# Windowed attention in steps of two units instead of one, in a fused attention and expert kernel

## The chip, the cores and the metric

The kernel runs on one core of one Trainium2 chip. The metric is the device time in microseconds (us). Of the core's engines, TensorE (PE in the profile; its weight loads are PEld) multiplies and transposes, ScalarE (ACT) does exponentials and copies, VectorE (DVE) does reductions, masks and copies, GpSimd (POOL) does small work and indirect transfers, and SyncE (SP) issues loads. Each engine runs its own list of instructions in order; they wait for each other on semaphores alone.

## The reference

Three stages follow each other. First attention with a window of 128 keys and 4 sink keys, on 4 batches of 8 heads, 768 positions, head size 64:

```python
scores = scale * np.matmul(q, k.transpose(0, 1, 3, 2))
is_sink = pos[None, :] < int(n_sink)
rel = pos[:, None] - pos[None, :]
in_window = (rel >= 0) & (rel < int(window))
scores = np.where(is_sink | in_window, scores, -1000000000.0)
scores = scores - np.max(scores, axis=-1, keepdims=True)
a = np.exp(scores)
a = a / (np.sum(a, axis=-1, keepdims=True) + 1e-09)
return np.matmul(a, v)
```

Its rows (3072 x 512) go through a mixture of 8 experts, each row through the one with the largest logit (`argmax(x @ w_gate + modality_bias)`), `gate_w * (relu(x @ w1[e]) @ w2[e])`, and last through a maxout: `max(max(x @ w1, x @ w2), x @ w3) @ w_out`. All in float32.

## The kernel before

A **unit** is one tile of 128 queries of one pair of heads. There are 16 head pairs of 6 tiles, so 96 units, numbered n, tile t = n % 6. A unit with t = 0 looks at 128 keys, t = 1 at 256, and t = 2 to 5 at 264 (8 sink keys among them). Four pairs are one batch b of 24 units, and c is the unit's place in it. Lines are those of the profile.

The engines pass a unit on like this, in float32:
- PE `scores` (L512): for each head, queries against keys, with 64 rows of the array (contraction over the head size). The two heads use different row halves.
- DVE `mask` (L1095): scale, mask and row minimum, per head, into `masked` (2 buffers).
- ACT `exps` (L827): exponential per head with its row sum, into `probs`.
- PE `turn_probs` (L524): 128x128 transposes, 4 of them (2 for t = 0), into a PSUM bank.
- ACT `keep_pT` (L835): one copy of that bank to `pT`.
- DVE `turn_sinks` (L1103) and POOL `spread_sinks` (L433): the sink columns, for t >= 2. PE `sinks` (L543) multiplies them first into bank 6.
- PE `values` (L554): `pT` against the values, with 64 columns of the array per head, added up in bank 6.
- DVE copies bank 6 to `oT` (L1135); PE `to_row` (L531) turns it and adds the gate logits, into bank 5; DVE `keep_rows` (L1116, L1119) scales that into `parts` and `x_rows`.

The order is written out by hand. In turn n of its loop PE does turn_probs(n+1), to_row(n-2), sinks(n), scores(n+3), values(n). ACT does exps(n+2) and then keep_pT(n+1). DVE does turn_sinks(n+1), every third turn `add_up` (row sums and reciprocals), keep_rows(n-2), mask(n+3), and then waits for values(n) and copies oT. 

The routing of batch b-1 is spread over the turns of batch b: DVE `route` at c = 1 to 8, PE `ranks` (L565 to L570) at c = 9, `place_read` and `place_write` on DVE at c = 9 and 10, `star_*` (which expert is loaded first) at c = 11 to 13 of the last batch, and at c = 12 to 17 POOL `scatter` (L441), an indirect write of 128 rows each. When the attention ends, POOL loads the first two tiles of sorted rows (L456), PE turns them (`turn_x`, L581) and multiplies them by the first expert's weights (L643), which SP has been loading since `star_ready`. From there the rest runs (experts, then maxout); the change does not touch it.

## Time and profile before

| | us |
|---|---|
| median of 3 runs (lowest, highest) | 977.6 (977.02, 978.31) |
| the profiled execution | 978.24 |
| its span in the profile | 976.6 |
| TensorE busy, of the span | 945.5 (97%), 5140 instructions |
| TensorE weight loads busy | 747.8 (77%) |
| VectorE busy | 402.3 (41%) |
| ScalarE busy | 313.4 (32%) |
| GpSimd busy | 95.6 (10%) |

The trace is of one execution; its times are from the start of the span. The profile's first rows on the attention end about 224 us into the span, and the rest, some 750 us, is experts and maxout. Matmuls are pipelined: the end of one is modelled, and the next begins before it. So the beginnings of the rows are read, and the differences between them. A row with a count (x4) merges instructions of one kind; its first number is the start of the first, its second the length from there to the end of the last. "[0.17 <-issue]" says that the engine was idle for 0.17 us before it and that nothing in the profile released it.

### The profile page before, as it was taken

The page shows a single profiled execution, that of the slowest core. Times are in us where ns is not written, and L with a number is a line of the kernel's source. Part 1 is how long each engine was busy: PE and PEld are TensorE (multiplying, and loading weights), DVE is VectorE, ACT ScalarE, POOL GpSimd, SP SyncE. Part 2 cuts the span into 40 slices and gives each one's busy share as a digit, 9 for nine tenths or more (in the row PEclk, how much of TensorE's full clock was granted, in tenths as well). Part 3 has the DMA queues.
Part 4 walks back from the last instruction along what each step waited for, and adds up shares of the span by engine and source line. Part 5 has one row for each costly group of instructions (what it writes and reads, how often), then busy time and mean ns, then how long its engine had stood idle before and what let it go on. Part 6 is the DMA issues. An engine that isn't in the chain of part 4 may idle for free.

```text
span 976.6 us, 15554 instructions
## 1 busy us (share of the span) xinstructions
PE 945.5 (97%) x5140; PEld 747.8 (77%) x5140; DVE 402.3 (41%) x1302; ACT 313.4 (32%) x759; POOL 95.6 (10%) x175
## 2 busy tenths in 40 slices
PE   6999999999999999999999779999999999999998
PEld 3676777765588888888888568888888888888886
DVE  5777686876522223522223663213123123032120
ACT  4666767663411113311113441211211212112111
POOL 3112222133000000000000140100100100000000
PEclk9999999999999999999999989999999999999999
DMA  4445655375611111611111040200200200100001
GB/s 134 145 166 168 205 174 198 105 232 189 235 55 43 43 43 43 215 43 43 43 43 43 32 119 1 65 22 1 75 11 0 86 0 1 43 1 22 22 0 46
DMA packets 32868, 77.00 MB, mean 79 GB/s; under 512 B 4400, under 2 KB 6448, under 8 KB 32816
## 3 DMA queue, kind: packets, MB, share of 16 engines
q1 hardware_dynamic: 21440, 48.50, 14.8%
q0 software_dynamic: 6080, 19.93, 6.5%
q10 hardware_dynamic: 5296, 7.92, 2.2%
q8 instruction: 28, 0.46, 0.2%
q14 instruction: 24, 0.20, 0.1%
HBM read 52.74 MB, written 23.59 MB: 78 GB/s over the span
## 4 chain that ended last, share of the span: by engine, by line
PE 72%; DMA 1%; POOL 0%; issue 0%; DVE 0%; ACT 0%; ACTq 0%; POOLq 0%
PE bank L586 22%; PE bank L588 22%; PE bank L587 22%; PE bank L615 2%; PE bank L697 1%; PE bank L581 1%; POOL yr L490 0%; DMA yr<-y_sorted,pos_out 0%; DMA y_sorted<-y 0%; DVE yT_lo L1463 0%; DVE y L1386 0%; DVE xT_lo L1368 0%; ACT yT_hi L991 0%; ACT o_sb L1012 0%; DVE yr L1456 0%
## 5 line engine op out<-in xcount | busy, mean ns | idle before, releaser
L588 PE MATMUL bank<-yT_hi,m_lo 128*128 128x512 f32 x432 | 168.1, 389 | 0.0
L827 ACT ACTIVATE probs<-masked,row_min 128x264 f32<-128x264 f32 (+1 forms) x192 | 93.4, 487 | 69.5 <-DVE row_min L1095 66.5
L586 PE MATMUL bank<-yT_hi,m_hi_b 128*128 128x512 f32 x288 | 112.0, 389 | 0.0
L587 PE MATMUL bank<-yT_lo,m_hi_b 128*128 128x512 f32 x288 | 112.0, 389 | 0.0
L1484 DVE TENSOR_TENSOR b_sb<-bank,a_sb 128x512 f32<-128x512 f32 x36 | 24.9, 692 | 187.7 <-PE bank L588 187.7
L588 PEld LDWEIGHTS bank<-yT_hi,m_lo 128*128 128x128 f32 x432 | 81.1, 188 | 16.8
L997 ACT ACTIVATE gT_hi<-g_sb 128x512 fp32r<-128x512 f32 x36 | 22.7, 632 | 200.1 <-DVE g_sb L1487 200.1
L1095 DVE CUSTOM_DVE_ANT_0 masked<-bank,masks 128x264 f32<-128x264 f32 (+1 forms) x192 | 70.6, 405 | 27.6 <-PE bank L512 26.7
L586 PE MATMUL bank<-w_hi,xT_hi 128*128 128x512 f32 x192 | 76.1, 396 | 1.4 <-DVE xT_lo L1368 1.1
L586 PE MATMUL bank<-w_hi,hT_hi 128*128 128x512 f32 x192 | 76.0, 396 | 0.0
L588 PE MATMUL bank<-w_hi,hT_lo 128*128 128x512 f32 x192 | 74.9, 390 | 0.0
L588 PE MATMUL bank<-w_hi,xT_lo 128*128 128x512 f32 x192 | 74.9, 390 | 0.0
L587 PE MATMUL bank<-w_lo,hT_hi 128*128 128x512 f32 x192 | 74.7, 389 | 0.0
L587 PE MATMUL bank<-w_lo,xT_hi 128*128 128x512 f32 x192 | 74.7, 389 | 0.0
L512 PE MATMUL bank<-kT,qT 64*128 64x264 f32 (+2 forms) x384 | 67.0, 428 | 7.9 <-DMA kT<-in_k_t 7.6
L524 PE MATMUL bank<-ident,probs 128*128 128x128 f32 x352 | 60.6, 292 | 2.1 <-ACT probs L827 2.1
L587 PEld LDWEIGHTS bank<-yT_lo,m_hi_b 128*128 128x128 f32 x288 | 54.1, 188 | 11.2
L586 PEld LDWEIGHTS bank<-yT_hi,m_hi_b 128*128 128x128 f32 x288 | 54.1, 188 | 11.2
L554 PE MATMUL bank<-pT,v_in 128*64 128x128 f32 x704 | 59.9, 287 | 0.0
L554 PEld LDWEIGHTS bank<-pT,v_in 128*64 128x64 f32 x704 | 36.6, 136 | 29.2 <-issue 22.7
L586 PE MATMUL bank<-yT_hi,m_hi_a 128*128 128x512 f32 x144 | 56.1, 390 | 1.4 <-DVE yT_lo L1463 1.4
L586 PE MATMUL bank<-mo_hi,gT_hi 128*128 128x512 f32 x144 | 56.5, 392 | 0.0
(207 smaller groups left out, 1540.3 us busy)
## 6 DMA issues: line engine op xcount, KB each, us to landing
w_sb<-in_moe_w SPq DMA_DIRECT2D x6, 2048.0 KB, 9.7
xr<-x_sorted POOLq DMA_DIRECT2D x28, 256.0 KB, 3.0
y_sorted<-y ACTq DMA_DIRECT2D x26, 256.0 KB, 2.0
kT<-in_k_t SPq DMA_DIRECT2D x16, 400.0 KB, 3.7
qT<-in_q_t SPq DMA_DIRECT2D x16, 384.0 KB, 3.0
v_in<-in_v_p SPq DMA_DIRECT2D x16, 384.0 KB, 3.0
out<-o_sb SPq DMA_DIRECT2D x24, 256.0 KB, 2.0
m_sb<-in_moe_w SPq DMA_DIRECT2D x6, 768.0 KB
```

The source lines that it names most:

```text
L512: pe.matmul(bank[2 * (n % 2) + hd][:, 0:win_of(t)], qT[g % 2][rows, t * P:(t + 1) * P], kT[g % 2][rows, win_at(t):win_at(t) + win_of(t)], ...
L524: mm = pe.transpose(bank[(4, 7)[n % 2]][:, col:col + P], probs[n % 2][:, hd, at:at + P], ident[:, :])
L554: mm = pe.matmul(bank[6][D * hd:D * hd + D, 0:P], v_in[g % 2][:, tile, D * hd:D * hd + D], pT[n % 2][:, col:col + P], start=t < 2 and w == ...
L581: mm = pe.transpose(bank[3 + par][:, c * P:(c + 1) * P], xr[par][:, c * P:(c + 1) * P], ident[:, :])
L586: pe.matmul(psum, a_hi, b_hi, start=first, stop=False)
L587: pe.matmul(psum, a_hi, b_lo, start=False, stop=False)
L588: return pe.matmul(psum, a_lo, b_hi, start=False, stop=last)
L615: mm = pe.transpose(bank[(5, 1)[par] + n][:, c * P:(c + 1) * P], h[par][:, f * P:(f + 1) * P], ident[:, :])
L827: last = act.activation(probs[n % 2][:, hd, 0:win_of(t)], masked[n % 2][:, hd, 0:win_of(t)], ACT.Exp, bias=row_min[:, n % 2, hd:hd + 1], s ...
L997: act.activation(gT_hi[:, f, :], g_sb[:, f % 2, :], ACT.Copy).then_inc(gT_hi_made, 1)
L1095: dve.tensor_tensor_reduce(out=masked[n % 2][:, hd, 0:win_of(t)], in0=bank[2 * (n % 2) + hd][:, 0:win_of(t)], in1=masks[:, min(t, 2), 0:wi ...
L1484: dve.tensor_tensor(b_sb[:, f % 2, :], bank[b0 + 1][:, :], a_sb[:, f % 2, :], ALU.max).then_inc(b_kept, 1)
```

## The change

The attention now goes in 48 steps k of two units, 2k and 2k+1. With 6 units per head pair each pair is three steps: tiles (0, 1), (2, 3), (4, 5). In turn k of its loop PE does turn_probs(k+1), to_row(k-1), sinks(k), scores(k+3), values(k), each for both units. ACT does keep_pT(k+1) first and then exps(k+2). DVE does turn_sinks(k+1), add_up(k+1), keep_rows(k-1), mask(k+3) and then the copy to oT, which now takes both units (256 columns of bank 6) at once; so do the two operations of keep_rows.

`probs`, `pT`, `sinkT` and `sink_cols` have four buffers instead of two; `masked` still has two, and so has `row_min`. Hence mask(k+3) waits for exps(k+2), unit by unit: the second unit's mask can't begin before the second unit's exponentials are done. scores(k) waits until step k-1 is masked; to_row(k) waits until oT of step k is copied, and oT has one buffer of two units. The routing steps are dealt out anew: route at c = 0 to 5 (c now counts steps, 12 to a batch), ranks at c = 5, place_write at c = 6, star at 6 and 7, scatter at 7 to 9, two at a time.

```diff
     TMAX = 32
     TW = TMAX + 2
-    SPARE_A, SPARE_B, SPARE_C = 589, 128, 1300
+    SPARE_A, SPARE_B, SPARE_C = 589, 128, 978
     GT = 4
-    COUNTS = 256 + QT * E
+    RANK, STAR, SCATTER = 5, 6, 7
+    RANKS = 2 * PW
+    COUNTS = RANKS + QT * E
+    NB = NUNITS // 2
+    BPP = QT // 2
+    BPB = UPB // 2
...
+        probs_a = [sb(one, f"probs_a{i}", [P, 2, WIN]) for i in range(2)]
-        sink_cols = [sb(one, f"sink_cols{i}", [P, P // SROWS, SROWS]) for i in range(2)]
+        sink_cols = [sb(one, f"sink_cols{i}", [P, P // SROWS, SROWS]) for i in range(4)]
-        oT = [sb(one, f"oT{i}", [P, P]) for i in range(2)]
+        oT = sb(one, "oT", [P, 2 * P])
+        probs_b = [sb(begin, f"probs_b{i}", [P, 2, WIN]) for i in range(2)]
+        pT_b = [sb(begin, f"pT_b{i}", [P, 4 * P]) for i in range(2)]
...
-            for n in range(NUNITS):
-                if n % QT >= 2:
-                    spread_sinks(n)
-                b, c = divmod(n, UPB)
-                if b and 12 <= c < 12 + QT:
-                    scatter(b - 1, c - 12)
+            for k in range(NB):
+                for n in (2 * k, 2 * k + 1):
+                    if n % QT >= 2:
+                        spread_sinks(n)
+                b, c = divmod(k, BPB)
+                if b and SCATTER <= c < SCATTER + BPP:
+                    for t in (2 * (c - SCATTER), 2 * (c - SCATTER) + 1):
+                        scatter(b - 1, t)
...
+            def scores(k):
+                if k >= 2:
+                    pe.wait_ge(masked_ready, 4 * (k - 1) + 4)
+                for n in (2 * k, 2 * k + 1):
...
+            def turn_probs(k):
+                if k:
+                    pe.wait_ge(pT_kept, 2 * k)
+                for n in (2 * k, 2 * k + 1):
+                    t = n % QT
+                    pe.wait_ge(exp_done, n + 1)
+                    for hd in range(2):
+                        for w in range(len(key_tiles(t))):
...
+            def to_row(k):
+                pe.wait_ge(oT_kept, 2 * k + 2)
+
+                pe.wait_ge(rows_kept, 2 * k + 1)
+                for u in range(2):
+                    pe.matmul(bank[5][:, u * PW:(u + 1) * PW], oT[:, u * P:(u + 1) * P], to_rows[:, k // BPP % PPB, :],
+                              start=True, stop=True).then_inc(rows_ready, 1)
+
...
+            def sinks(k):
+
+                if k:
+                    pe.wait_ge(oT_kept, 2 * k)
+                for n in (2 * k, 2 * k + 1):
...
+                for k in range(NB):
+                    b, c = divmod(k, BPB)
+                    if k + 1 < NB:
+                        turn_probs(k + 1)
+                    if b and c == RANK + 1:
                         pe.wait_ge(ranks_read, b)
-                    if n >= 2:
-                        to_row(n - 2)
-                    sinks(n)
-                    if n + 3 < NUNITS:
-                        scores(n + 3)
-                    if b and c == 9:
-
-                        pe.wait_ge(rows_kept, n)
+                    if k:
+                        to_row(k - 1)
+                    sinks(k)
+                    if k + 3 < NB:
+                        scores(k + 3)
+                    if b and c == RANK:
+
+                        pe.wait_ge(rows_kept, 2 * k + 1)
                         ranks(b - 1)
-                    values(n)
-                to_row(NUNITS - 2)
...
+            def exps(k):
+                for n in (2 * k, 2 * k + 1):
+                    t = n % QT
+                    act.wait_ge(masked_ready, 2 * n + 2)
+                    if k >= 2:
+
+                        act.wait_ge(probs_turned, n - 3)
+                        if (n - 4) % QT >= 2:
+                            act.wait_ge(sinks_turned, sinks_until(n - 4) + 1)
+                    for hd in range(2):
+                        last = act.activation(probs[n % 4][:, hd, 0:win_of(t)], masked[n % 2][:, hd, 0:win_of(t)], ACT.Exp,
+                                              bias=row_min[:, n % 2, hd:hd + 1], scale=-1.0,
+                                              accum_out=row_sum[:, t, hd:hd + 1])
+                    last.then_inc(exp_done, 1)
+
+            def keep_pT(k):
+                for n in (2 * k, 2 * k + 1):
+                    width = 2 * P * len(key_tiles(n % QT))
+                    act.wait_ge(probs_turned, n + 1)
+                    act.activation(pT[n % 4][:, 0:width], bank[(4, 7)[n % 2]][:, 0:width], ACT.Copy).then_inc(pT_kept, 1)
...
                 exps(0)
                 exps(1)
                 keep_pT(0)
-                for n in range(NUNITS):
-                    if n + 2 < NUNITS:
-                        exps(n + 2)
-                    if n + 1 < NUNITS:
-                        keep_pT(n + 1)
-                    b, c = divmod(n, UPB)
-                    if b and c == 4:
+                for k in range(NB):
+                    if k + 1 < NB:
+                        keep_pT(k + 1)
+                    if k + 2 < NB:
+                        exps(k + 2)
+                    b, c = divmod(k, BPB)
+                    if b and c == 2:
                         route(b - 1)
                 tail()
 
...
+            def mask(k):
+
+                for n in (2 * k, 2 * k + 1):
+                    t = n % QT
+                    if k:
+                        dve.wait_ge(exp_done, n - 1)
+                    for hd in range(2):
+                        dve.wait_ge(scores_ready, 2 * n + hd + 1)
+                        dve.tensor_tensor_reduce(
+                            out=masked[n % 2][:, hd, 0:win_of(t)], in0=bank[2 * (n % 2) + hd][:, 0:win_of(t)],
+                            in1=masks[:, min(t, 2), 0:win_of(t)], scale=-SCALE, scalar=3.0e38, op0=ALU.add, op1=ALU.min,
+                            accum_out=row_min[:, n % 2, hd:hd + 1]).then_inc(masked_ready, 1)
+
...
+            def batch(k):
+                if k == 0:
+                    add_up(0)
+                if k + 1 < NB:
+                    turn_sinks(k + 1)
+                    add_up(k + 1)
+                if k:
+                    keep_rows(k - 1)
+                if k + 3 < NB:
+                    mask(k + 3)
+
+                dve.wait_ge(values_done, 2 * k + 2)
+                dve.tensor_copy(oT[:, :], bank[6][:, 0:2 * P]).then_inc(oT_kept, 2)
...
             with dve.If(near > 0):
                 make_mask(2)
+                mask(1)
                 mask(2)
+                for k in range(NB):
+                    b, c = divmod(k, BPB)
+                    if b >= 2 and c == 1:
 
                         dve.wait_ge(x_scattered, 16 * QT * (b - 1))
+                    batch(k)
+                    if k == 2:
+                        modality_bias()
+                    if b and c < RANK:
+                        route(b - 1, c)
+                    if b and c == RANK:
+                        route(b - 1, c)
+                        place_read(b - 1)
+                    if b and c == RANK + 1:
                         place_write(b - 1)
+                    if b == B - 1 and c == STAR:
                         star_most()
+                    if b == B - 1 and c == STAR + 1:
                         star_index()
                         star_flag()
```

PE in the second head pair of the program (units 6 and 7; `bank` is PSUM, `ident` the identity for transposes). Before:

```order
L531 MATMUL bank<-to_rows,oT 128x144 [waits rows_kept,oT_kept]
L512 MATMUL bank<-kT,qT 128x264 [waits v_loaded1,oT_kept]
L512 MATMUL bank<-kT,qT 128x264
L554 MATMUL bank<-pT,v_in 64x128 [waits pT_kept]
L554 MATMUL bank<-pT,v_in 64x128
L524 MATMUL bank<-ident,probs 128x128 [waits exp_done]
L524 MATMUL bank<-ident,probs 128x128 x3
L531 MATMUL bank<-to_rows,oT 128x144 [waits rows_kept,oT_kept]
L512 MATMUL bank<-kT,qT 128x264 [waits oT_kept]
L512 MATMUL bank<-kT,qT 128x264
L554 MATMUL bank<-pT,v_in 64x128 [waits pT_kept]
L554 MATMUL bank<-pT,v_in 64x128 x3
```

After, a whole turn of the loop (k = 3):

```order
L542 MATMUL bank<-ident,probs_a 128x128 [waits exp_done,pT_kept]
L542 MATMUL bank<-ident,probs_a 128x128 x3
L542 MATMUL bank<-ident,probs_a 128x128 [waits exp_done]
L542 MATMUL bank<-ident,probs_a 128x128 x3
L550 MATMUL bank<-to_rows,oT 128x144 [waits rows_kept,oT_kept]
L550 MATMUL bank<-to_rows,oT 128x144
L528 MATMUL bank<-kT,qT 128x128 [waits masked_ready,qk_loaded0,v_loaded1,oT_kept]
L528 MATMUL bank<-kT,qT 128x128
L528 MATMUL bank<-kT,qT 128x256 x2
L575 MATMUL bank<-pT_b,v_in 64x128 [waits pT_kept]
L575 MATMUL bank<-pT_b,v_in 64x128 x5
L542 MATMUL bank<-ident,probs_b 128x128 [waits exp_done,pT_kept]
```

Before, each unit passes through transposes (L524), to_row (L531), scores (L512) and values (L554); now two units' rows of each kind stand together, so the sequence of kinds is run through once for two units.

DVE at the same place, before (`masked`, `row_min` from the scores in `bank`; `oT` from the values):

```order
L1095 ISA masked,row_min<-bank,masks 128x128 [waits scores_ready]
L1095 ISA row_min 128x1
L1095 ISA masked,row_min<-bank,masks 128x128 [waits scores_ready]
L1095 ISA row_min 128x1
L1135 COPY oT<-bank 128x128 [waits values_done]
L1103 STREAM_TRANSPOSE sinkT<-probs 128x32 [waits exp_done]
L1109 TENSOR_SCALAR sum_eps<-row_sum 128x6 [waits exp_done]
L1110 RECIPROCAL inv_sum<-sum_eps 128x6 [waits vec_step]
L1116 TENSOR_TENSOR parts<-bank,inv_sum 128x16 [waits rows_ready,vec_step]
```

After:

```order
L1147 TENSOR_TENSOR parts<-bank,inv_sum 128x2x16 [waits rows_ready,vec_step]
L1150 TENSOR_TENSOR x_rows<-bank,inv_sum 128x2x128
L1123 ISA masked,row_min<-bank,masks 128x128 [waits scores_ready,exp_done]
L1123 ISA row_min 128x1
L1123 ISA masked,row_min<-bank,masks 128x128 [waits scores_ready]
L1123 ISA row_min 128x1
L1123 ISA masked,row_min<-bank,masks 128x256 [waits scores_ready,exp_done]
L1123 ISA row_min 128x1
L1123 ISA masked,row_min<-bank,masks 128x256 [waits scores_ready]
L1123 ISA row_min 128x1
L1167 COPY oT<-bank 128x256 [waits values_done]
```

The masks of two units stand ahead of one oT copy of 256 columns, and the first mask instruction of each unit waits for exponentials too.

POOL through the scatter of the first batch (L433 and L444 spread the sinks, L441 and L452 are the indirect writes). Before:

```order
L433 TENSOR_TENSOR sink_cols<-sinkT,own_block 128x128 [waits sinks_turned,sinks_spread] x23
L441 DMA x_sorted<-x_rows,pos 25600x512 [waits pos_ready]
L441 DMA x_sorted<-x_rows,pos 25600x512
L433 TENSOR_TENSOR sink_cols<-sinkT,own_block 128x128 [waits sinks_turned,sinks_spread]
L441 DMA x_sorted<-x_rows,pos 25600x512
L433 TENSOR_TENSOR sink_cols<-sinkT,own_block 128x128 [waits sinks_turned,sinks_spread]
L441 DMA x_sorted<-x_rows,pos 25600x512
L433 TENSOR_TENSOR sink_cols<-sinkT,own_block 128x128 [waits sinks_turned,sinks_spread]
L441 DMA x_sorted<-x_rows,pos 25600x512
L433 TENSOR_TENSOR sink_cols<-sinkT,own_block 128x128 [waits sinks_turned,sinks_spread]
L441 DMA x_sorted<-x_rows,pos 25600x512
L433 TENSOR_TENSOR sink_cols<-sinkT,own_block 128x128 [waits sinks_turned,sinks_spread] x12
```

After:

```order
L444 TENSOR_TENSOR sink_cols<-sinkT,own_block 128x128 [waits sinks_turned,sinks_spread] x25
L452 DMA x_sorted<-x_rows,pos 25600x512 [waits pos_ready]
L452 DMA x_sorted<-x_rows,pos 25600x512
L444 TENSOR_TENSOR sink_cols<-sinkT,own_block 128x128 [waits sinks_turned,sinks_spread] x2
L452 DMA x_sorted<-x_rows,pos 25600x512 x4
L444 TENSOR_TENSOR sink_cols<-sinkT,own_block 128x128 [waits sinks_turned,sinks_spread] x14
L452 DMA x_sorted<-x_rows,pos 25600x512 [waits pos_ready]
```

The six writes stood one or two at a time between spreads; now two, then two and two together, since the step (0, 1) between them has no sinks.

## Rows read from the trace of the kernel before

**Rows 1.** Windows: busy time by engine, granted clock, over the attention's steady part.
```profile
20.00:220.00 200.00, 199.27 (x1704) 140.81 (x1703) 150.74 (x848) 139.32 (x462) 42.70 (x80) 1.00 0.52 174
```

**Rows 2.** Timeline of PEld, 60 to 73 us: start, length, engine, line, operation, count, [idle].
```profile
60.10 0.42 PEld L524 LDWEIGHTS bank<-ident,probs 128*128 128x128 f32 x4 [0.17 <-issue]
...
61.16 0.30 PEld L512 LDWEIGHTS bank<-kT,qT 64*128 64x128 f32 x4
61.58 0.42 PEld L554 LDWEIGHTS bank<-pT,v_in 128*64 128x64 f32 x8
...
64.44 0.20 PEld L524 LDWEIGHTS bank<-ident,probs 128*128 128x128 f32 x2 [0.17 <-issue]
64.61 0.30 PEld L531 LDWEIGHTS bank<-to_rows,oT 128*128 128x128 f32 x2
...
68.12 0.20 PEld L554 LDWEIGHTS bank<-pT,v_in 128*64 128x64 f32 x4 [0.34 <-issue]
68.49 0.42 PEld L524 LDWEIGHTS bank<-ident,probs 128*128 128x128 f32 x4 [0.17 <-issue]
68.88 0.30 PEld L531 LDWEIGHTS bank<-to_rows,oT 128*128 128x128 f32 x2
69.33 0.30 PEld L512 LDWEIGHTS bank<-kT,qT 64*128 64x128 f32 x4
...
70.56 0.42 PEld L524 LDWEIGHTS bank<-ident,probs 128*128 128x128 f32 x4 [0.17 <-issue]
70.95 0.30 PEld L531 LDWEIGHTS bank<-to_rows,oT 128*128 128x128 f32 x2
...
71.61 0.30 PEld L512 LDWEIGHTS bank<-kT,qT 64*128 64x128 f32 x4
72.26 0.42 PEld L554 LDWEIGHTS bank<-pT,v_in 128*64 128x64 f32 x8 [0.34 <-issue]
72.85 0.20 PEld L524 LDWEIGHTS bank<-ident,probs 128*128 128x128 f32 x2 [0.17 <-issue]
```

**Rows 3.** Timeline of PEld: turn_probs of unit 8 and of unit 92.
```profile
30.25 0.42 PEld L524 LDWEIGHTS bank<-ident,probs 128*128 128x128 f32 x4 [0.17 <-ACT probs L827]
```
```profile
213.36 0.42 PEld L524 LDWEIGHTS bank<-ident,probs 128*128 128x128 f32 x4 [0.17 <-issue]
```

**Rows 4.** Timeline, 219 to 221 us: the last transposes and the copy that waits for them.
```profile
219.36 0.42 PEld L524 LDWEIGHTS bank<-ident,probs 128*128 128x128 f32 x4 [0.17 <-ACT probs L827]
```
```profile
220.06 0.60 ACT L835 ACTIVATE pT<-bank 128x512 f32<-128x512 f32 x1 [0.40 <-PE bank L524]
```

**Rows 5.** Timeline of ACT from 70.9 us.
```profile
70.90 0.52 ACT L827 ACTIVATE probs<-masked,row_min 128x264 f32<-128x264 f32 x1 [0.26 <-DVE row_min L1095]
...
71.82 0.19 ACT L827 ACTIVATION_READ_ACCUMULATOR probs<-masked,row_min 128x1 f32 x1
71.92 0.58 ACT L835 ACTIVATE pT<-bank 128x512 f32<-128x512 f32 x1
```

**Rows 6.** Timeline of DVE from 70.4 us.
```profile
70.43 0.43 DVE L1095 CUSTOM_DVE_ANT_0 masked<-bank,masks 128x264 f32<-128x264 f32 x1
70.78 0.08 DVE L1095 DVE_READ_ACCUMULATOR2_ANT row_min<- 128x1 f32 x1
70.78 0.29 DVE L1135 COPY oT<-bank 128x128 f32<-128x128 f32 x1
```

**Rows 7.** Timeline of PEld: the ranks of the routing, between scores and values.
```profile
87.42 0.30 PEld L565 LDWEIGHTS bank<-onehots,before 128*128 128x128 f32 x2 [0.25 <-DVE x_rows L1119]
...
88.18 0.42 PEld L554 LDWEIGHTS bank<-pT,v_in 128*64 128x64 f32 x8
```

**Rows 8.** Timeline of POOL: an indirect write.
```profile
202.50 1.01 POOL L441 DMA_INDIRECT x_sorted<-x_rows,pos  x1 [0.27 <-issue]
```

**Rows 9.** Timeline of PE: the first tiles of sorted rows are turned.
```profile
224.92 1.28 PE L581 MATMUL bank<-ident,xr 128*128 128x128 f32 x8 [0.89 <-DMA xr<-x_sorted]
```

**Rows 10.** Windows, as in rows 1, just after.
```profile
226.00:230.00 4.00, 3.88 (x7) 1.65 (x6) 2.14 (x13) 4.00 (x7) 0.00 (x0) 0.57 0.00 0
```

More of the change, by code:

```diff
@@ L131, in build_program @@
         masked = [sb(one, f"masked{i}", [P, 2, WIN]) for i in range(2)]
-        probs = [sb(one, f"probs{i}", [P, 2, WIN]) for i in range(2)]
-        pT = [sb(one, f"pT{i}", [P, 4 * P]) for i in range(2)]
+        probs_a = [sb(one, f"probs_a{i}", [P, 2, WIN]) for i in range(2)]
+        pT_a = [sb(one, f"pT_a{i}", [P, 4 * P]) for i in range(2)]
         spare_b = sb(one, "spare_b", [P, SPARE_B])
@@ L399, in _ @@
                           ).then_inc(windows_made, 1)
-            for i in range(2):
+            for i in range(4):
                 pool.memset(sinkT[i][:, :], 0.0)
@@ L505, in _ @@
         def _(pe):
-            def scores(n):
-                g, t = divmod(n, QT)
-                if t == 0:
-                    pe.wait_ge(qk_loaded[g % 2], 32 * (g // 2) + 32)
-                for hd in range(2):
-                    rows = slice(D * hd, D * hd + D)
-                    pe.matmul(bank[2 * (n % 2) + hd][:, 0:win_of(t)], qT[g % 2][rows, t * P:(t + 1) * P],
-                              kT[g % 2][rows, win_at(t):win_at(t) + win_of(t)], start=True, stop=True
-                              ).then_inc(scores_ready, 1)
@@ new lines, in values @@
+            def values(k):
+                pe.wait_ge(pT_kept, 2 * k + 2)
+                for n in (2 * k, 2 * k + 1):
+                    g, t = divmod(n, QT)
+                    tiles = key_tiles(t)
+                    for w, tile in enumerate(tiles):
+                        for hd in range(2):
+                            col = (len(tiles) * hd + w) * P
+                            mm = pe.matmul(bank[6][D * hd:D * hd + D, n % 2 * P:n % 2 * P + P], v_in[g % 2][:, tile, D * hd:D * hd + D],
+                                           pT[n % 4][:, col:col + P], start=t == 0 and w == 0, stop=w == len(tiles) - 1,
+                                           skip_group_check=True)
+                            if w == hd == n % 2 == 0 and (k == 0 or k % BPP == BPP - 1):
+                                mm.then_inc(qk_free, 1)
+                    mm.then_inc(values_done, 1)
@@ L573, in _ @@
             scores(0)
-            scores(1)
             pe.wait_ge(near_ready, 1)
@@ L745, in _ @@
             with pe.If(near > 0):
+                pe.wait_ge(masked_ready, 4)
+                scores(1)
                 turn_probs(0)
@@ L1088, in make_mask @@
                 step(dve.tensor_scalar(masks[:, t, 0:n], kept[:, t, 0:n], -NEG, NEG, ALU.mult, ALU.add))
-            def mask(n):
-                t = n % QT
-                for hd in range(2):
-                    dve.wait_ge(scores_ready, 2 * n + hd + 1)
-                    dve.tensor_tensor_reduce(
-                        out=masked[n % 2][:, hd, 0:win_of(t)], in0=bank[2 * (n % 2) + hd][:, 0:win_of(t)],
-                        in1=masks[:, min(t, 2), 0:win_of(t)], scale=-SCALE, scalar=3.0e38, op0=ALU.add, op1=ALU.min,
-                        accum_out=row_min[:, n % 2, hd:hd + 1]).then_inc(masked_ready, 1)
@@ L1119, in keep_rows @@
                 dve.tensor_tensor(
[L1120 to L1135 removed]
+                    x_rows[:, xbuf, t:t + 2, hp * P:(hp + 1) * P].rearrange("p u (h d) -> p u h d", h=2),
@@ L1275, in _ @@
             dve.tensor_copy(near_i[:, :], fits[:, 0:1]).then_inc(near_ready, 1)
-            for n in range(2):
-                make_mask(n)
-                mask(n)
+            make_mask(0)
+            make_mask(1)
+            mask(0)
             dve.wait_ge(near_ready, 1)
```

165 lines of the change are left out of this document (55 added, 110 removed).

## The prediction

> **What bounds the kernel now.** The windows view first: over the attention's steady part the granted clock is 1.00 throughout, TensorE counts as busy for 199 of 200 us, yet its weight loads fill only 141 of them, and VectorE and ScalarE are at 151 and 139 [rows 1]. So nobody but TensorE is close to full, and its busy time hides gaps. The timeline of its weight loads shows them: within every unit 0.34 us before the values and 0.17 us before the transposes, released by nothing the profile shows [rows 2]. Six units take from 60.10 to 72.85, 12.75 us [rows 2]. From unit 8 to unit 92, 14 such groups, it is 213.36 - 30.25 = 183.1 us [rows 3]; 14 x 12.75 is 178.5, and the other 4.6 is the routing, three times.
>
> **Splitting a unit into streaming and fixed cost.** The same kind of work stands there in two sizes, so the slope can be told from the constant [rows 2]. Transposes: 0.17 us for two (64.44 to 64.61), 0.39 for four (70.56 to 70.95), so 0.11 each. Values: 0.37 for the four loads of tile 0 (68.12 to 68.49), 0.59 for eight (72.26 to 72.85), so 0.44 streams and 0.15 is fixed. Scores: 0.42 for 128 columns (61.16 to 61.58), 0.65 for 264 (71.61 to 72.26), so 0.45 streams and 0.20 is fixed. To_row and what follows it: 0.45 without sinks (68.88 to 69.33), 0.66 with them (70.95 to 71.61), so sinks are 0.21; the two passes of 144 columns of to_row, at 0.11 per 128, are 0.24, which leaves 0.21 fixed. The transposes come out at -0.05 (their head start). Fixed in sum: 0.51 us a unit, at three places: full array to half rows, half rows to half columns, half columns to full. Check: streams of a group are 22 transposes 2.42, to_row 1.44, sinks 0.84, scores 2.45, values 2.42, together 9.57; with 6 x 0.51 it is 12.63 against 12.75 seen.
>
> The Trainium skill (TensorEngine Tiling (Array Packing), Key Properties) says that a change of the tiling mode drains the engine. The gaps stand just where the mode changes, so the trace agrees; read as waits for other engines instead, they would not halve in the new order.
>
> **The change on TensorE.** The same streams, but the three mode changes come once for two units. Steps are A (tiles 0, 1), B (2, 3), C (4, 5). In the turn of A: transposes of B 0.88, to_row 0.48, scores 0.65, values 0.66, fixed 0.51, sum 3.18. Turn of B: 0.88 + 0.48 + 0.42 + 0.90 + 0.88 + 0.51 = 4.07. Turn of C: 0.66 + 0.48 + 0.42 + 0.90 + 0.88 + 0.51 = 3.85. Sum 11.10 us a head pair instead of 12.75, if it never waits.
>
> **The new wait.** It will. ScalarE's copies come ahead of its exponentials, oT is copied behind two masks, and a mask needs the exponentials two units back because `masked` still has two buffers. Turn of A, from the start of its transposes: the first copy to pT starts 0.70 later [rows 4]; each copy takes 0.48 (0.58 less the 0.09 by which ScalarE's neighbours overlap, the accumulator read from 71.82 to 72.01 against 71.92) [rows 5]; so 0.70 + 0.96 = 1.66. Two units of exponentials at 1.02 (70.90 to 71.92) end at 3.70; with the accumulator read 0.09 and a hand-over 0.04 (70.86 to 70.90) at 3.83 [rows 5, 6]. The mask of the second unit, two heads at 0.35, ends at 4.53 [rows 6]. The oT copy of 256 columns is not in the trace: 128 take 0.29, and a mask over 264 columns 0.43 [rows 6]; between these I take 0.42, near the upper since the width is near. With a hand-over, to_row of the next turn can start at 5.00. TensorE itself would be there at 3.18 + 0.83 = 4.01. So the turn of B waits about 1 us. From to_row the rest of turn B is 4.07 - 0.83 = 3.24, so C starts at 8.24, and C's own 3.85 ends at 12.09. In B and C the same chain arrives just when TensorE does (in C 0.06 late, out of phase with the next chain, so free). **A head pair takes 12.09 instead of 12.75 us.** The bounds: never waiting, 11.10; every hop of the chain (ten) 0.05 late and the full copy 0.58, 12.8.
>
> VectorE has room: in a turn of B it needs 0.4 for sinks, 0.35 add_up, 0.5 keep_rows, 1.4 masks, 0.42 oT, 3.1 of 4.1 us. ScalarE: at most 0.96 + 2.04 = 3.0. The added wait of mask is hidden behind the scores in B and C (first scores ready about when the exponentials are), and in A it is part of the chain above. Behind it on VectorE stands only oT, for which TensorE's to_row and sinks wait: that is the 1 us.
>
> **Routing.** Ranks still stand between scores and values: 0.76 us from their first load to the values [rows 7], so +0.7 each time (bounds 0.5 and 1.4, the last being what the routing costs now per batch, 4.6 / 3 less 0.1). The wait for place_read in the next turn falls into the 1 us wait of A. choose_logits delays one mask, 0.1. Three times 0.8 is 2.4 against 4.6. POOL's indirect writes take 1.01 us each [rows 8], now in twos. The two behind a B's spreads end about 8.1 us from A's start, and C's two spreads behind them at 8.9, before C's sinks at 9.4, then four run while A has no sinks: nothing, against up to 1.3 us three times if a spread is late.
>
> **Start and end.** At the start exponentials of units 0 to 3 come before the first copy; going through it by the same durations I get unit 8 at 30.1 us against 30.25 [rows 3]: 0.1 gained, with 1.5 either way, since there engines wait for first loads and for each other as the steady part does not show. At the end sorted rows are turned 224.92 - 213.36 = 11.56 us after unit 92's transposes [rows 9]; with shorter last turns I get 10.9: 0.6 gained, and 1 us either way for the loads that now share the queues. The star is chosen as early as before by the clock, so the first weights are there.
>
> **The sum.** 14 x 12.09 + 2.4 = 171.7 against 183.1: 11.4 gained, with start and end 12.1. The profiled execution took 978.24 (span 976.6), so 966.1; it stands 0.6 above the median 977.6, on which basis the forecast is **965.5 us**.
>
> **Rivals.**
> - *No waiting.* The chain is shorter than I add it (copies, exponentials and masks overlap more), and TensorE is bound by its streams: 14 x 0.99 = 13.9 more gained, 951.6; halfway is 958. For it: 0.51 us gaps are its only idle time now. Against it: masked has two buffers, which is in the code. Chance 0.12 for the neighbourhood below 959.
> - *The wait eats the gain.* Longer copies and late hops in all three turns bring a pair to 12.5 or more, so that 14 x 0.25 is left: 972 to 977. For it: in before, each step of the chain had a whole unit of slack; against it: each duration is a row. 0.17, of it 0.06 within 0.2% of no change.
> - *The gaps are not mode changes* but a cost per instruction, and don't halve. Then TensorE alone needs 12.75, plus the chain's 1 us in A: 13.7 a pair, 14 us slower, 991. Against it: constant 0.34 and 0.17 in rows with different work. 0.03.
> - *Slower through the clock.* TensorE now stands still about 1 us in each A-to-B. After the idle time ahead of 224.92, the granted clock was 0.57 of full in 226 to 230, that is mostly at 1.2 GHz of 2.4 [rows 9, 10]. If it falls so in the attention, the streams of a pair (9.6 us) double, 9 us a pair lost at worst; the gain of 12 is gone once more than 1.3 of 14 pairs run at the low level; two pairs give 983, half of them 1028. Against it: 1.00 over 200 us with weight loads at 70%, and they would be at 74% [rows 1]. 0.05 for a time above 979.5.
>
> The Trainium skill (TensorE: Matmul & The Clock Gate, "A second HAM failure mode: psum-queue depth-cycling") tells of a kernel in which short idles between groups of matmuls, as it cycled through banks, made the clock go to and fro. No row of the attention here shows it; by that rule the last rival would be the outcome.
>
> **Chances and range.** The forecast's own case (959 to 972) has 0.63. Adding up: faster by over 0.2% (2 us, about what a measurement of this kernel tells from no change) 0.86, within it 0.06, slower 0.08. The range 955 to 975 leaves out about 0.2: some 0.07 below and 0.13 above.
>
> **What would show it.** Right: PEld rows of scores and values at one gap of 0.34 per two units; to_row in the turn of B starting 5.0 us after A's transposes, released by oT; other turns without waits; 12.1 us a pair; clock 1.00; ranks about 0.7 longer turns. Wrong: a pair at 11.1 or over 12.5, the B wait absent or in all turns, a clock below 1.00 before 210 us, or sinks that wait for POOL.

## The result, and the profile after

The change makes the kernel a little faster: 974.17 us median (7 runs, 973.29 to 974.92) against 977.5 (7 runs, 976.61 to 979.07), ratio 0.9965, 95% interval 0.9953 to 0.9976. That is 3.3 us of the 12.1 that were forecast. The profiled execution took 973.32 (span 971.7) against 978.24 (span 976.6), 4.9 us less; the medians lie closer because these two executions stand on opposite sides of theirs.

The attention does what was forecast. First the windows view of its steady part (columns: window, length; busy time and instructions of PE, PEld, DVE, ACT, POOL; granted clock, DMA share, GB/s), against [rows 1]; then the timeline of the weight loads over one head pair, against [rows 2]; then the transposes of units 8 and 92, against [rows 3].

```profile
20.00:200.00 180.00, 171.90 (x1620) 135.02 (x1614) 135.76 (x712) 131.37 (x444) 38.14 (x74) 1.00 0.50 167
```

```profile
66.08 0.85 PEld L542 LDWEIGHTS bank<-ident,probs_b 128*128 128x128 f32 x8 [0.17 <-issue]
...
68.45 0.64 PEld L575 LDWEIGHTS bank<-pT_a,v_in 128*64 128x64 f32 x12 [0.33 <-issue]
...
71.03 0.54 PEld L550 LDWEIGHTS bank<-to_rows,oT 128*128 128x128 f32 x4 [0.73 <-DVE oT L1167]
...
78.19 0.86 PEld L542 LDWEIGHTS bank<-ident,probs_a 128*128 128x128 f32 x8 [0.17 <-issue]
```

```profile
29.59 0.85 PEld L542 LDWEIGHTS bank<-ident,probs_a 128*128 128x128 f32 x8 [0.17 <-issue]
...
202.08 0.85 PEld L542 LDWEIGHTS bank<-ident,probs_a 128*128 128x128 f32 x8 [0.17 <-issue]
```

The gaps of 0.34 and 0.17 us stand once for two units. From the transposes of B at 66.08 to those at 78.19 it is 12.11 us (forecast 12.09). The to_row in the turn of B is the only one released late, by oT, 4.95 us after A's transposes at 66.08 (forecast 5.00). Unit 92 is turned at 202.08 instead of 213.36: 11.3 us gained, forecast 11.5 (11.4 from unit 8 on and 0.1 at the start).

Then most of it is given back. TensorE's timeline at the hand-over from attention to experts, against [rows 9]:

```profile
211.93 0.76 PE L550 MATMUL bank<-to_rows,oT 128*128 128x144 f32 x4 [0.59 <-DVE oT L1167]
218.30 2.21 PE L601 MATMUL bank<-ident,xr 128*128 128x128 f32 x8 [5.61 <-DMA xr<-x_sorted]
220.30 5.79 PE L663 MATMUL bank<-w_sb,xT_all 128*128 128x512 f32 x8
225.92 0.32 PE L586 MATMUL bank<-onehots,before 128*128 128x48 f32 x2
...
254.30 0.47 PE L606 MATMUL bank<-w_hi,xT_hi 128*128 128x512 f32 x1 [1.32 <-DVE xT_lo L1399]
```

The same five places before, from its timeline: 

```profile
226.32 5.39 PE L643 MATMUL bank<-w_sb,xT_all 128*128 128x512 f32 x8
231.55 0.32 PE L565 MATMUL bank<-onehots,before 128*128 128x48 f32 x2
...
259.67 0.47 PE L586 MATMUL bank<-w_hi,xT_hi 128*128 128x512 f32 x1 [1.06 <-DVE xT_lo L1368]
```

From unit 92's transposes to the turn of the sorted rows it is 16.22 us, before 11.56, forecast 10.9. So 4.66 us go there, and 5.3 against the forecast. From the turn to the first product 2.00 instead of 1.40, from there to the ranks (L586) 5.62 instead of 5.23, and from the ranks to the first product of the loop (L606) 28.38 instead of 28.12: 1.25 us more. Of 11.28 us, 5.37 are left at 254.30 (the last line of each fence, the first product of the loop over the experts); 4.9 at the end of the span.

Why the sorted rows are late is in the timeline of POOL, and for the loads in the view of one tile (times of issue from first to last, and the time to landing):

```profile
202.48 0.96 POOL L452 DMA_INDIRECT x_sorted<-x_rows,pos  x1 [0.30 <-issue]
...
206.23 0.40 POOL L444 TENSOR_TENSOR sink_cols<-sinkT,own_block 128x128 f32<-128x128 f32 x1 [0.55 <-DVE sinkT L1133]
211.28 1.19 POOL L469 DMA_DIRECT2D xr<-x_sorted  x2 [4.65 <-DMA x_sorted<-x_rows,pos]
```

```profile
L353 SPq DMA_DIRECT2D w_sb<-in_moe_w x2: 388/393/398, 201.3 to 210.6; - x2
...
DMA to landing us min/median/max: 10.3/10.5/10.8
```

```profile
L469 POOL DMA_DIRECT2D xr<-x_sorted x2: 573/598/623, 211.3 to 211.9; - x2
...
DMA to landing us min/median/max: 7.0/7.2/7.5
```

And the same of before:

```profile
L342 SPq DMA_DIRECT2D w_sb<-in_moe_w x2: 388/393/398, 202.6 to 213.7; - x2
```

```profile
L456 POOL DMA_DIRECT2D xr<-x_sorted x2: 573/600/626, 221.9 to 222.5; - x2
...
DMA to landing us min/median/max: 3.0/3.0/3.0
```

The weights of the first expert are loaded at nearly the same time from the start of the span as before (w1 at 201.3 against 202.6), while the attention ends 11 us earlier. So w1's 2 MB now run beside the last indirect writes, and GpSimd, done with its spreads at 206.6, waits until 211.28 for these to land. The end of the writes also releases w2's 2 MB, at 210.6, just ahead of the sorted rows, which then take 7.2 us to land instead of 3.0. Before, w2 had been issued 8 us ahead of them. The windows in the idle time and behind it show the clock (0.55 and 0.50), against [rows 10], and the share of the DMA engines, 1.03 while the sorted rows are under way:

```profile
214.00:218.00 4.00, 0.00 (x0) 0.00 (x0) 2.83 (x16) 0.00 (x0) 0.00 (x0) 0.55 1.03 394
218.00:222.00 4.00, 3.70 (x10) 2.27 (x11) 0.00 (x0) 2.05 (x4) 0.00 (x0) 0.50 0.39 144
```

### The profile page after: what moved, and what is told of

Read it like the earlier page. It is cut to its first block, busy times and chain, and to the rows that moved or that the text cites. A ratio compares the mean times of both kernels' runs of the same rounds, so it can differ in the third digit from the quotient of the medians.

```text
span 971.7 us, 15602 instructions
## 1 busy us (share of the span) xinstructions
PE 925.3 (95%) x5140; PEld 749.8 (77%) x5140; DVE 392.6 (40%) x1190; ACT 310.9 (32%) x759; POOL 96.0 (10%) x177
## 4 chain that ended last, share of the span: by engine, by line
PE 72%; DMA 1%; POOL 0%; issue 0%; DVE 0%; ACT 0%; ACTq 0%; POOLq 0%
PE bank L606 23%; PE bank L608 22%; PE bank L607 22%; PE bank L635 2%; PE bank L717 1%; PE bank L601 1%; POOL yr L503 0%; DMA yr<-y_sorted,pos_out 0%; DMA y_sorted<-y 0%; DVE y L1417 0%; DVE yT_lo L1494 0%; DVE xT_lo L1399 0%; ACT yT_hi L1016 0%; ACT o_sb L1037 0%; DVE yr L1487 0%
## 5 line engine op out<-in xcount | busy, mean ns | idle before, releaser
L606 PE MATMUL bank<-yT_hi,m_hi_b 128*128 128x512 f32 x288 | 112.2, 389 | 0.0
L606 PE MATMUL bank<-w_hi,xT_hi 128*128 128x512 f32 x192 | 76.2, 397 | 1.7 <-DVE xT_lo L1399 1.3
L606 PE MATMUL bank<-w_hi,hT_hi 128*128 128x512 f32 x192 | 76.1, 396 | 0.0
L528 PE MATMUL bank<-kT,qT 64*128 64x264 f32 (+2 forms) x384 | 54.0, 401 | 10.5 <-DMA kT<-in_k_t 7.5
L606 PEld LDWEIGHTS bank<-yT_hi,m_hi_b 128*128 128x128 f32 x288 | 54.1, 188 | 11.2
L606 PE MATMUL bank<-yT_hi,m_hi_a 128*128 128x512 f32 x144 | 56.2, 390 | 1.4 <-DVE yT_lo L1494 1.4
L606 PE MATMUL bank<-mo_hi,gT_hi 128*128 128x512 f32 x144 | 56.5, 393 | 0.0
L607 PE MATMUL bank<-mo_lo,gT_hi 128*128 128x512 f32 x144 | 56.1, 390 | 0.0
L608 PE MATMUL bank<-mo_hi,gT_lo 128*128 128x512 f32 x144 | 56.1, 390 | 0.0
L607 PE MATMUL bank<-yT_lo,m_hi_a 128*128 128x512 f32 x144 | 56.1, 390 | 0.0
L968 ACT ACTIVATE xT_hi<-bank 128x512 fp32r<-128x512 f32 x25 | 15.3, 613 | 121.0 <-PE bank L601 121.0
## 6 DMA issues: line engine op xcount, KB each, us to landing
w_sb<-in_moe_w SPq DMA_DIRECT2D x6, 2048.0 KB, 10.5
```

The lines of the kernel that those rows point to most:

```text
L528: pe.matmul(bank[2 * (n % 2) + hd][:, 0:win_of(t)], qT[g % 2][rows, t * P:(t + 1) * P], kT[g % 2][rows, win_at(t):win_at(t) + win_of(t)], ...
L606: pe.matmul(psum, a_hi, b_hi, start=first, stop=False)
L607: pe.matmul(psum, a_hi, b_lo, start=False, stop=False)
L608: return pe.matmul(psum, a_lo, b_hi, start=False, stop=last)
L968: act.activation(xT_hi[par][:, :], bank[3 + par][:, :], ACT.Copy).then_inc(xT_hi_made, 1)
```

## The experiments

Theory 1: the loss at the hand-over is the collision of these loads. Rivals: the place of the writes in GpSimd's order (2), and the fall of TensorE's clock (3). The gains below are between medians, against 974.2 for the changed kernel; the ratio and its 95% interval are against the kernel before on the same chip, where its median was 977.2 to 978.0.

**1. w2 held until the sorted rows are there.**

```diff
                 if loaded is w2_loaded:
-                    sp.wait_ge(x_scattered, 16 * QT * (B - 1))
+                    for par in range(2):
+                        sp.wait_ge(x_loaded[par], 16)
```

> The changed kernel, except that SyncE issues the load of w2 (2 MB) only when both loads of sorted rows (xr) have landed. Theory 1 (the 5.3 us lost at the hand-over are the loads of sorted rows, held up by the weight loads beside them): xr lands about 3.0 us after its issue, as before, instead of 5.9 to 7.2; the turn of the sorted rows (L601) starts about 215.2 instead of 218.3, all behind it 3 us earlier: about 971.2 us. Theory 2 (only the place of the indirect writes in GpSimd's order counts, the loads beside them do not): nothing, 974.2. Theory 3 (the loss is TensorE's lower clock after its idle time): the idle time shrinks but the clock still falls, so at most 1 us: 973.2.

Measured: 968.58 us, ratio 0.9903 (0.9885 to 0.9921). The turn of the sorted rows, from the view of the tile xr and the timeline of PE:

```profile
DMA to landing us min/median/max: 3.2/3.2/3.2
```

```profile
214.97 1.29 PE L602 MATMUL bank<-ident,xr 128*128 128x128 f32 x8 [1.77 <-DMA xr<-x_sorted]
216.37 5.31 PE L664 MATMUL bank<-w_sb,xT_all 128*128 128x512 f32 x8
```

Landing 3.2 instead of 7.2 us, the turn 3.3 earlier. Theory 1 holds, and the medians put it at 5.6 us, more than the 3 it expected: the idle time shrinks from 5.61 to 1.77, and the turn runs at the high clock, 1.29 instead of 2.21. The two profiled spans are 4.5 apart (967.2 and 971.7); the five executions lie between 966.3 and 969.9.

**2. Both loads held until the sorted rows are there** (the same wait, ahead of w1 instead of w2; w2 follows at once).

> The changed kernel, except that both weight loads, w1 and w2, are issued only when the two loads of sorted rows have landed. Theory 1: the last indirect write (202.48) lands in about 3 us instead of 7, xr is issued at once after GpSimd's last spread (206.6) and lands by 210; the sorted rows are turned as soon as TensorE comes there (213.4), and the first weights, loading from 210, are there at 216 to 217, so the first product (L663) starts near 216.7 instead of 220.30: 3.6 us gained, 970.6. Theory 2: xr is issued at 211.3 as now; nothing gained, or 2 to 3 us lost because w1 now comes later. Theory 3: at most 1 us gained.

Measured: 973.28 us, ratio 0.9964 (0.9954 to 0.9975). Timelines of POOL and of PE:

```profile
207.78 1.20 POOL L470 DMA_DIRECT2D xr<-x_sorted  x2 [1.12 <-issue]
```

```profile
212.56 1.04 PE L602 MATMUL bank<-ident,xr 128*128 128x128 f32 x8
219.63 6.17 PE L664 MATMUL bank<-w_sb,xT_all 128*128 128x512 f32 x8 [6.03 <-DMA w_sb<-in_moe_w]
```

The first half came true: the last write is issued at 202.52, as in the changed kernel, but without w1 beside the writes they no longer hold up xr (207.78 instead of 211.28), and the rows are turned without any wait. So theory 2 is out: the place of the writes did not change. But w1, issued at 211.7 together with w2, is there only at 219.6, 7.9 us later: the wait moved to the weights, and of the 3.6 us that theory 1 expected 0.9 came.

**3 and 5. TensorE kept busy in the idle time**, with 12 and with 6 products whose result is not used.

```diff
+                pe.wait_ge(masked_ready, 2 * NUNITS)
+                for _ in range(12):
+                    pe.matmul(bank[0][:, :], ident[:, :], to_rows[:, :, :].rearrange("p a c -> p (a c)")[:, 0:512],
+                              start=True, stop=True)
                 turn_x(0, 0)
```

> The changed kernel with 12 products of 128x512 more (their result is not used) on TensorE between the last row product of the attention and the turn of the sorted rows, to fill the idle 5.6 us. Theory 3 (clock): the granted clock stays 1.00, and the 5 us come back: 969.5. Theory 1: the sorted rows still land at 218.2; the clock stays 1.00, the 8 first products take 3.4 instead of 5.6 us and the turn 1.3 instead of 2.2, so the ranks come some 2.8 us earlier and the time is about 971.4; since the kernel before had the same fall of the clock behind its idle time, this is mostly not the loss against the forecast. If the fall costs nothing on the path: 974.2.

> The changed kernel with 6 unused products of 128x512 on TensorE between the last row product and the turn of the sorted rows: 5.3 us by the 10.5 us that 12 of them took, so that they end when the sorted rows land (218.2). With the clock at full all through, the way from the turn of the sorted rows to the ranks takes 4.9 us, as with 12 of them, instead of 7.6: 2.7 us gained against the changed kernel, 971.4. If the fall of the clock were no part of the loss: 974.2.

Measured: with 12, 976.56 (ratio 0.9989, 0.9979 to 0.9998); with 6, 972.88 (0.9950, 0.9936 to 0.9964). Twelve took 10.5 us, twice what was planned, so the turn came late, at 222.89, and neither 969.5 nor 971.4 was met. With 6, the timeline of PE:

```profile
212.56 5.36 PE L679 MATMUL bank<-to_rows,ident 128*128 128x512 f32 x12
219.29 0.66 PE L601 MATMUL bank<-ident,xr 128*128 128x128 f32 x4 [1.36 <-DMA xr<-x_sorted]
220.37 0.66 PE L601 MATMUL bank<-ident,xr 128*128 128x128 f32 x4 [0.42 <-DMA xr<-x_sorted]
220.86 3.60 PE L663 MATMUL bank<-w_sb,xT_all 128*128 128x512 f32 x8
224.29 0.32 PE L586 MATMUL bank<-onehots,before 128*128 128x48 f32 x2
```

The granted clock was 1.00 through 200 to 230 in both. From the turn to the ranks it is 5.00 us instead of 7.62, 2.6 saved as expected; but xr landed 1 us later this time (8.2 against 7.2), so 1.3 us of it show in the median, and 1.6 where the loop over the experts begins (252.68 for 254.30). The clock costs 2.6 us here, but before it had cost 1.6 already: 6.63 us for the same way (224.92 to 231.55). Theory 3 explains 1.0 of the loss.

**4. Four buffers of `masked` and `row_min`** in the place of two, and a mask waits for `exp_done` of n - 4 (the one warm-up exponential of ScalarE writes to `gsum` instead of `row_sum`).

> The changed kernel with four buffers of masked and row_min instead of two; a mask waits for the exponentials of four units back. If the wait of step B (to_row 0.73 us late, released by oT) comes from the two buffers, it goes, and a head pair takes 11.1 to 11.4 us instead of 12.12: 14 x 0.85 = 12 us earlier at the end of the attention; behind it the loads of sorted rows and the star hang on the steps, so 8 to 12 us of it stay: 962 to 966. Rival: the chain of copies and exponentials on ScalarE sets the A to B wait whatever the buffers; the pair stays within 0.2 us of 12.12 and the time at 974.

Measured: 964.43 us, ratio 0.9864 (0.9848 to 0.9879). Timeline of PEld:

```profile
63.95 0.85 PEld L543 LDWEIGHTS bank<-ident,probs_b 128*128 128x128 f32 x8 [0.17 <-issue]
...
68.15 0.55 PEld L551 LDWEIGHTS bank<-to_rows,oT 128*128 128x128 f32 x4
...
75.31 0.86 PEld L543 LDWEIGHTS bank<-ident,probs_a 128*128 128x128 f32 x8 [0.17 <-issue]
```

A pair takes 11.36 us, and the wait of to_row is gone: it needs the two buffers.

**6. w2 held, and the star one step earlier** (`star_most` at step 5, index and flag at step 6).

> The changed kernel with w2 held until the sorted rows have landed (as in the first experiment) and the star, the choice of the first expert, one step earlier, so that w1's load is issued 4 us earlier (197.3 instead of 201.26) and is done by 206. Theory 1: the last indirect write then lands about 2.5 us after its issue, xr is issued as soon as GpSimd has done its last spread (207), lands at 210, before TensorE is done with the attention (212.6); no idle time, no fall of the clock; ranks near 218 instead of 221.5 of the first experiment: 965.5. If w1's load only moves the collision to the earlier indirect writes: as the first experiment, 968.6.

Measured: 966.77 us, ratio 0.9897 (0.9882 to 0.9912). Timelines of POOL and of PE:

```profile
202.58 0.96 POOL L453 DMA_INDIRECT x_sorted<-x_rows,pos  x1 [0.30 <-issue]
...
210.54 1.19 POOL L470 DMA_DIRECT2D xr<-x_sorted  x2 [3.70 <-DMA x_sorted<-x_rows,pos]
```

```profile
213.60 1.32 PE L602 MATMUL bank<-ident,xr 128*128 128x128 f32 x8 [0.69 <-DMA xr<-x_sorted]
215.00 3.70 PE L664 MATMUL bank<-w_sb,xT_all 128*128 128x512 f32 x8
```

The rival expectation holds for the writes: they land late again, 7.3 us after the last is issued (GpSimd goes on at 209.9; in the changed kernel 8.1), although w1, issued at 197.37, was there by 208.7. It ran beside the last four of the six. The median is between the two forecasts, 1.8 us below the first experiment, but the intervals of the two overlap. Between the two profiled executions (965.9 and 968.95) the turn comes 1.4 us earlier, and the clock stays at 1.00, so that the 8 first products (L664) take 3.70 instead of 5.31. That the shorter wait keeps the clock up is not shown: two executions of the first experiment took 966.3 and 966.4 us, with the same mean clock over the span (0.993) as this one.

**7. The kernel before, with w2 held.**

> The kernel before with w2's load held until the sorted rows have landed. There w2 was issued 8 us ahead of xr and xr landed in 3.0 us: if the collision is a matter of how the changed kernel's steps fall and not of w2's load as such, nothing changes: 977.2, within 1 us. If w2's load costs the sorted rows something there too, or the indirect writes, 1 to 3 us faster.

Measured: 977.02 us, ratio 0.9993 (0.9984 to 1.0002): no difference that can be told. The collision is made by the change. The timeline of PE in this execution, against [rows 9]:

```profile
225.40 1.30 PE L582 MATMUL bank<-ident,xr 128*128 128x128 f32 x8 [0.97 <-DMA xr<-x_sorted]
226.80 3.70 PE L644 MATMUL bank<-w_sb,xT_all 128*128 128x512 f32 x8
```

The idle time is 0.97 us, a little longer than the 0.89 of the kernel before, and yet the 8 first products take 3.70 us and not 5.39: the clock was 1.00 here in 226 to 230, where the kernel before had 0.57.

**8 and 9. ScalarE's order by itself**: exps ahead of keep_pT in the changed kernel, and keep_pT ahead of exps in the kernel before.

```diff
                 for k in range(NB):
-                    if k + 1 < NB:
-                        keep_pT(k + 1)
                     if k + 2 < NB:
                         exps(k + 2)
+                    if k + 1 < NB:
+                        keep_pT(k + 1)
```

> The changed kernel with ScalarE's order turned back: exps(k+2) ahead of keep_pT(k+1), steps of two units kept. Theory A: the wait of step B (oT 0.73 us late) comes because two copies stand ahead of the exponentials for which the masks wait; without them the second mask ends 0.96 us earlier, the wait goes, and a pair takes about 11.4 instead of 12.12: 14 x 0.7 = 10 us faster, 964.5. Theory B: the copies, now behind 2 us of exponentials, come late for the next transposes and values, TensorE waits in all three steps, and a pair takes 12.5 or more: 980 or more.

> The kernel before, steps of one unit, with ScalarE's order as the change has it: keep_pT(n+1) ahead of exps(n+2). This is the second half of the change by itself. The eighth experiment took it out of the changed kernel and won 11 us. If it costs the same in steps of one unit: the exponentials wait for the copy, the copy for the next transposes, and the mask two units on, which needs the buffer, for the exponentials; in a turn of 2.0 us that chain is 0.7 to the copy, 0.6 for it, 1.02 for the exponentials, 0.7 for the mask and 0.3 for oT, 3.4 us against 2.2 until oT is wanted: some 1 us a unit or 90 us at worst if the mask that waits is the one ahead of the oT that is wanted next; 1000 to 1060. If in steps of one unit it costs nothing (the masks come from an earlier turn): 977.5.

Measured: 963.23 us (ratio 0.9853, 0.9838 to 0.9868), and 992.06 (1.0152, 1.0137 to 1.0168). Timeline of PEld in experiment 8:

```profile
63.64 0.85 PEld L542 LDWEIGHTS bank<-ident,probs_b 128*128 128x128 f32 x8 [0.17 <-issue]
...
67.64 0.55 PEld L550 LDWEIGHTS bank<-to_rows,oT 128*128 128x128 f32 x4
...
74.80 0.86 PEld L542 LDWEIGHTS bank<-ident,probs_a 128*128 128x128 f32 x8 [0.17 <-issue]
```

Timelines of PEld and ACT in experiment 9:

```profile
60.27 0.42 PEld L524 LDWEIGHTS bank<-ident,probs 128*128 128x128 f32 x4 [0.44 <-ACT probs L827]
...
62.60 0.42 PEld L524 LDWEIGHTS bank<-ident,probs 128*128 128x128 f32 x4 [0.21 <-ACT probs L827]
```

```profile
60.96 0.60 ACT L835 ACTIVATE pT<-bank 128x512 f32<-128x512 f32 x1 [0.75 <-PE bank L524]
61.46 0.51 ACT L827 ACTIVATE probs<-masked,row_min 128x264 f32<-128x264 f32 x1
```

Theory A: a pair takes 11.16 us, a hair above the 11.10 of never waiting, with the two buffers untouched. In steps of one unit the new order costs 14 us. Neither of the two forecasts (1000 to 1060, and 977.5) was met, and the chain is another than I expected: not the mask but a loop. The copy waits for the transposes (60.27 to 60.96), the exponentials for the copy (61.46), the next transposes for the exponentials (62.60), 2.33 us for this turn, where a turn took 2.12 on average before. So of the two halves of the change, the steps of two units bring 977.5 to 963.2, and ScalarE's new order takes 11 us of that away.

**10. Exps first, star one step earlier, w2 held**, the three edits together.

> Steps of two units, ScalarE's order turned back (exps first), the star one step earlier, and w2 held until the sorted rows have landed: three edits that were tried apart. Theory 1 with Theory A: the gains add, 11.0 (eighth experiment) and 7.4 (sixth), so 974.2 - 18.4 = 955.8; the hand-over from the last row product to the turn of the sorted rows is 1 to 2 us instead of 7.3, at full clock. If the w1 load and the indirect writes now bind (the writes land 7 us after their issue wherever the attention ends): 958 to 960.

Measured: 957.37 us (5 runs, 957.3 to 958.59), ratio 0.9796 (0.9783 to 0.9809): the lowest median of all, 20 us below the kernel before and 17 below the changed one. The turn of the sorted rows waits in two pieces, since the writes land 7.3 us after the last is issued here too (192.71 to 200.0):

```profile
203.54 0.66 PE L602 MATMUL bank<-ident,xr 128*128 128x128 f32 x4 [1.21 <-DMA xr<-x_sorted]
204.51 0.66 PE L602 MATMUL bank<-ident,xr 128*128 128x128 f32 x4 [0.31 <-DMA xr<-x_sorted]
```

The sum of the parts (955.8) was missed by 1.6 us. In the traces as much goes far behind the change. The loop over the experts begins 10.1 us earlier than in the sixth experiment (236.87 for 246.93) and the maxout's products as well (549.78 for 559.88), but the spans differ by 8.5 us only. The first product of the maxout, in experiment 10 and in 6:

```profile
549.78 0.80 PE L607 MATMUL bank<-yT_hi,m_hi_a 128*128 128x512 f32 x1 [1.41 <-DVE yT_lo L1495]
```

```profile
559.88 0.50 PE L607 MATMUL bank<-yT_hi,m_hi_a 128*128 128x512 f32 x1 [1.41 <-DVE yT_lo L1495]
```

In the tenth the clock is still low there (0.50 in 548 to 552), in the sixth it was 1.00 from 560 on.

**11. Exps first, w1 behind the writes, w2 behind the sorted rows.**

> Steps of two units, exps first, w1's load issued only when the indirect writes of the first three batches have landed, w2's when the sorted rows have: each transfer alone or nearly. Theory 1: the last write (192.5) lands after 4.7 us, as with both loads held, xr and w1 are issued at about 197.3, xr lands at 201 to 203, w1, 2 MB at some 400 GB/s beside it, at 204; the first product starts at 204.5 instead of 210.55 of the eighth experiment: 6 us less, and the clock stays up: 956. If w1 alone takes as long as it did beside w2 (7.8 us): 205.1 and the clock may fall, 958.

Measured: 958.53 us, ratio 0.9800 (0.9787 to 0.9814), the same as the tenth within the intervals, and nearer the second forecast (958) than the first (956). Timelines of POOL and SP:

```profile
191.84 0.96 POOL L455 DMA_INDIRECT x_sorted<-x_rows,pos  x1 [0.30 <-issue]
```

```profile
194.75 9.77 SPq L356 DMA_DIRECT2D w_sb<-in_moe_w  x2
```

w1's issue waits for the writes alone, so they landed within 2.9 us of the last one's start, where beside w1 they took 8.1 (experiment 8, 192.49 to 200.6). That w1 stretches them is thereby shown on both sides. The sorted rows were not alone, though: issued at 196.6, 1.9 us behind w1, they took 6.6 us to land. TensorE waited 1.72 us for them, and the clock fell to 0.50 from 203.5 on.

## Why the prediction was right and wrong

- *Streaming and fixed cost, three mode changes for two units*: right. A pair that never waits was put at 11.10; experiment 8 has 11.16. That the fixed cost halves is shown by it; that it is the mode change, and nothing else at the same three places, rests on the prediction's argument.
- *The new wait of step B*: right in place, releaser and size (to_row 4.95 after the transposes for 5.00, of it 0.73 idle just before it and 0.21 before the second unit's transposes; a pair 12.11 for 12.09). Its cause was given as two things together, copies ahead of the exponentials and two buffers of `masked`; experiments 8 and 4 take away one each, and the wait goes.
- *Routing and start*: the sum up to unit 92 is right within 0.2 us (11.3 for 11.5), but by luck. Unit 8 at 29.59 was 0.5 earlier than forecast (within its 1.5), and from there to unit 92 it took 172.5 us for 171.7: 10.6 gained for 11.4, since what comes on top of the 14 pairs is 2.9 us and not 2.4.
- *The end*: this step failed. "With shorter last turns I get 10.9: 0.6 gained, and 1 us either way for the loads that now share the queues": it was 16.2. The term was mis-sized by 5.3 us, more than the bound given. It has no price for the landing of the writes: before, they had landed by 213.7, long ahead of GpSimd's last spread (220.4). Now the writes, beside w1, became the later of the two (4.65 us), and w2 then more than doubled the landing (7.2 us for 3.0). "The star is chosen as early as before by the clock, so the first weights are there" was true and the root of it: kept at the old time, the 4 MB fell on an end that had moved 11 us forward. Experiments 1, 2, 7 and 11 show it: without w2 beside them the sorted rows land in 3.2 us, without w1 the writes no longer hold them up, and the kernel before doesn't care. With the collision lessened the time is 966.8 (experiment 6), near the forecast of 965.5, but that version also moves the star, so the nearness is no proof of the sum.
- *The clock*: 1.00 up to 214 us, as forecast. The fall in the idle time costs 2.6 us (experiment 5), 1.0 of them more than before; the forecast has no term for that. With the slower start of the loop it makes the 1.25 us that go behind the turn.
- *The rivals*: 974.2 lies in the 972 to 977 of "The wait eats the gain" and just inside the range up to 975, but both by chance: the gain was eaten, though not by the wait that the rival named; the pair stayed at 12.1. No rival named the loads at the hand-over.

The Trainium skill (DMA: Bandwidth & Descriptors, "Issuing engines are not separate DMA queues") says that transfers started by different engines run on the same 16 DMA engines and interleave. The trace agrees: 3.0 us to land alone, 7.2 behind a 2 MB load that SyncE issued, with the DMA engines' share at 1.03. Weighed against the end of the attention, this rule spoke against the change, and I had left it at "1 us". Whether the transfers hold each other up in these engines or in the memory was not parted here.

## What to carry to other kernels

When a stage becomes shorter by 11 us, list what runs by the clock beside its end, and redo the timeline of each DMA there: bulk loads that were hidden now run beside small transfers that are on the path. Hold a bulk load behind the small one that is wanted first; that was one wait, and between medians it was worth more (5.6 us) than the change as it stood (3.3). And take a change apart: one half was worth 14 us, the other cost 11.

## What the hardware showed beyond that

Two loads of 256 KB took 3.0 us each to land alone, 7.2 to 8.2 with a 2 MB load issued less than 1 us ahead of them, and 6.6 with one issued 1.9 us ahead (experiment 11). Indirect writes landed within 2.9 us of the last one's start alone, and 7.3 to 8.1 us after it beside a 2 MB load; in the kernel before, where they were further apart and w1 was issued 5.8 us ahead of the last, it was 5.3.

TensorE's clock fell in or behind idle times of 5.6 us (0.50), 1.77 (0.78 in a window of 4 us), 1.72 (0.50) and 0.89 [rows 9, 10], but stayed at 1.00 behind 0.69 (experiment 6), 0.97 (7), 1.21 (10) and 1.36 (5). So the length of the idle time alone does not decide it, and what does was not found. It also differs where the kernel is all but the same, as between the kernel before and experiment 7. The same holds far behind the attention, where the clock comes back later in some executions, at a cost of 1.6 us (experiment 10 against 6). Executions of one version lie up to 3.6 us apart, so differences of under 2 us between medians of four or five, such as the first experiment against the sixth, are not to be read as effects.
